# The order of TensorE's matmuls in the score step and the output step of a chunked gated attention

## The edit

In S, TensorE waits for both decayed k and decayed q before anything else. Then it makes the three score matmuls of the first head, the three transposes of k, and the three score matmuls of the second head; before, the transposes came first and the two heads alternated in the scores. In Y it waits for both masked heads at the start. Then it goes chunk by chunk, the state matmul and the two matmuls of scores times v; before, all state matmuls came first. The start flag is now set on the first matmul of each chunk. The count and the sizes of the matmuls are the same.

```diff
                 elif name == "S":
-                    pe.wait_ge(s_qkd, 2 * u + 1)
-                    for c in range(NCH):
-                        mm = pe.transpose(banks[2][:, c * R:(c + 1) * R], k_dm[0:R, c * CH:(c + 1) * CH],
-                                          ident[0:R, 0:R])
-                    mm.then_inc(s_kt, 1)
                     pe.wait_ge(s_qkd, 2 * u + 2)
-                    for c in range(NCH):
-                        at = slice(c * CH, (c + 1) * CH)
-                        for a in range(2):
-                            rows = slice(a * LANE, a * LANE + D)
+                    for a in range(2):
+                        rows = slice(a * LANE, a * LANE + D)
+                        for c in range(NCH):
+                            at = slice(c * CH, (c + 1) * CH)
                             mm = pe.matmul(banks[a][:, at], k_dm[rows, at], q_dm[rows, at], start=True, stop=True)
-                            if c == NCH - 1:
-                                mm.then_inc(s_sc, 1)
+                        mm.then_inc(s_sc, 1)
+                        if a == 0:
+                            for c in range(NCH):
+                                mm = pe.transpose(banks[2][:, c * R:(c + 1) * R], k_dm[0:R, c * CH:(c + 1) * CH],
+                                                  ident[0:R, 0:R])
+                            mm.then_inc(s_kt, 1)
...
                 elif name == "Y":
-                    pe.wait_ge(s_sm, 2 * u + 1)
+                    pe.wait_ge(s_sm, 2 * u + 2)
                     if i == 0 and f >= 2:
                         pe.wait_ge(s_yc, 2 * (u - 1))
-                    opened = False
                     for c in range(NCH):
-                        state = st_in(i, f, c)
-                        if state is None:
-                            continue
+                        at = slice(c * CH, (c + 1) * CH)
                         if c:
                             pe.wait_ge(s_st, NCH * u + c)
-                        at = slice(c * CH, (c + 1) * CH)
-                        pe.matmul(y_bank[0:R, at], state[0:R, :], q_dm[0:R, at], start=not opened, stop=False,
-                                  skip_group_check=True)
-                        opened = True
-                    pe.wait_ge(s_sm, 2 * u + 2)
-                    for c in range(NCH):
-                        at = slice(c * CH, (c + 1) * CH)
+                        state = st_in(i, f, c)
+                        if state is not None:
+                            pe.matmul(y_bank[0:R, at], state[0:R, :], q_dm[0:R, at], start=True, stop=False,
+                                      skip_group_check=True)
                         for a in range(2):
                             mm = pe.matmul(y_bank[a * LANE:a * LANE + D, at],
                                            v_tm[:, c, (2 * n + a) * D:(2 * n + a + 1) * D], sc_sb[:, a, at],
-                                           start=False, stop=True, skip_group_check=True)
+                                           start=state is None, stop=True, skip_group_check=True)
                     mm.then_inc(s_y, 1)
```

## What the kernel has to compute

```python
for t in range(S):                                   # B, H, S, D = 2, 8, 768, 48
    state = alpha[:, :, t, :, None] * state + einsum('bhd,bhe->bhde', k[:, :, t], v[:, :, t])
    y[:, :, t] = einsum('bhd,bhde->bhe', q[:, :, t], state)
x = y.transpose(0, 2, 1, 3).reshape(B * S, H * D)    # 1536 x 384
xn = x / sqrt(mean(x * x) + 1e-6) * rms_g
x = (silu(xn @ w_gate) * (xn @ w_val)) @ w_out
out = sum over e of p[:, e] * (relu(x @ w1[e]) @ w2[e])
```

## Baseline

| | before |
|---|---|
| median of 3 runs | 761.66 us (760.96 to 762.54) |
| profiled execution, its own time | 760.96 us |
| its span in the profile | 759.1 us |
| mean granted TensorE clock | 0.982 |
| PE busy | 725.5 us (96%) |
| DVE, ACT, POOL busy | 292.0, 177.2, 204.0 us |

### One profiled run, no edit

How to read it: one execution, slowest core, us unless ns; L and a number is a source line. 1 busy time by engine, 2 the same in 40 slices (tenths; PEclk the granted TensorE clock), 3 DMA queues, 4 the chain that set the end, 5 groups by cost and what they waited for, 6 DMA issues and landing times.

```text
span 759.1 us, 11735 instructions
## 1 busy us (share of the span) xinstructions
PE 725.5 (96%) x4398; PEld 705.5 (93%) x4398; DVE 292.0 (38%) x497; ACT 177.2 (23%) x346; POOL 204.0 (27%) x175
## 2 busy tenths in 40 slices
PE   4569999999999999999999999999999999999998
PEld 3449999899999999999999999999999999999998
DVE  6775655655565445312222222222222212221222
ACT  2543224323432234223111111111111111111111
POOL 3383741121112113865960008200074000000000
PEclk9778999999999999999999999999999999999999
DMA  9799316000701000220130003100021000000000
GB/s 172 175 158 160 82 41 106 1 9 5 122 0 51 1 1 0 85 83 1 48 118 0 0 0 107 60 0 0 0 83 41 0 0 0 0 19 12 31 31 31
DMA packets 71629, 34.84 MB, mean 46 GB/s; under 512 B 53808, under 2 KB 70576, under 8 KB 71600
## 3 DMA queue, kind: packets, MB, share of 16 engines
q1 hardware_dynamic: 71600, 34.44, 20.2%
HBM read 31.48 MB, written 2.36 MB: 45 GB/s over the span
## 4 chain that ended last, share of the span: by engine, by line
PE 86%; POOL 1%; DVE 0%; ACT 0%; issue 0%; DVEq 0%
PE hid_ps L893 15%; PE hid_ps L895 15%; PE hid_ps L894 15%; PE out_ps L900 12%; PE out_ps L902 12%; PE out_ps L901 12%; PE at_ps L934 1%; PE at_ps L980 1%; PE at_ps L948 1%; PE at_ps L973 1%; PE at_ps L958 1%; POOL hid_lo L550 1%; PE at_ps L940 0%; DVE act_sb L853 0%; ACT hid_hi L665 0%; PE at_ps L992 0%
## 5 line engine op out<-in xcount | busy, mean ns | idle before, releaser
L872 DVE SCALAR_TENSOR_TENSOR hid_lo<-hid_ps,hid_hi 128x384 fp32r<-128x384 f32 x128 | 71.4, 558 | 283.5 <-ACT hid_hi L684 283.5
L684 ACT ACTIVATE hid_hi<-hid_ps 128x384 fp32r<-128x384 f32 x128 | 63.0, 492 | 336.6 <-PE hid_ps L895 336.6
L550 POOL TENSOR_TENSOR hid_lo<-act_sb,hid_hi 128x384 fp32r<-128x384 f32 x48 | 50.6, 1054 | 199.1 <-ACT hid_hi L665 199.1
L893 PE MATMUL hid_ps<-x2h,w1h_even 128*128 x192 | 64.8, 338 | 0.0
L893 PE MATMUL hid_ps<-x2h,w1h_odd 128*128 x192 | 64.8, 338 | 0.0
L895 PE MATMUL hid_ps<-x2h,w1l_even 128*128 x192 | 64.7, 337 | 0.0
L895 PE MATMUL hid_ps<-x2h,w1l_odd 128*128 x192 | 64.7, 337 | 0.0
L902 PE MATMUL out_ps<-w2h_odd,hid_lo 128*128 128x384 f32 x192 | 64.7, 337 | 0.0
L902 PE MATMUL out_ps<-w2h_even,hid_lo 128*128 128x384 f32 x192 | 64.7, 337 | 0.0
L900 PE MATMUL out_ps<-w2h_odd,hid_hi 128*128 128x384 f32 x192 | 64.6, 336 | 0.0
L900 PE MATMUL out_ps<-w2h_even,hid_hi 128*128 128x384 f32 x192 | 64.6, 336 | 0.0
(11 more groups left out here) (172 smaller groups left out, 1507.3 us busy)
## 6 DMA issues: line engine op xcount, KB each, us to landing
stage<-in_moe_w_dram SPq DMA_DIRECT2D x32, 384.0 KB, 3.1
x<-in_alpha_dram SPq DMA_DIRECT2D x8, 288.0 KB, 3.8
stage<-in_moe_w_out_dram SPq DMA_DIRECT2D x4, 576.0 KB, 4.0
stage<-in_moe_w_gate_dram SPq DMA_DIRECT2D x8, 216.0 KB, 5.1
stage<-in_moe_w_val_dram SPq DMA_DIRECT2D x8, 216.0 KB, 4.1
a_tm<-in_alpha_dram SPq DMA_DIRECT2D x9, 192.0 KB, 5.0
k_tm<-in_k_dram SPq DMA_DIRECT2D x9, 192.0 KB, 5.4
q_tm<-in_q_dram SPq DMA_DIRECT2D x9, 192.0 KB, 4.8
```

Of the source, the lines that this page charges most:

```text
L550: pool.tensor_tensor(hid_lo[:, n % 2, :], act_sb[:, n % 2, :], hid_hi[:, n % 2, :].bitcast(F32), ALU.subtract).then_inc(s_hl, 1)
L684: act.activation(hid_hi[:, f % 2, :], hid_ps[f % 2][:, :], ACT.Relu).then_inc(s_eh, 1)
L872: dve.scalar_tensor_tensor(out=hid_lo[:, f % 2, :], in0=hid_ps[f % 2][:, :], scalar=0.0, in1=hid_hi[:, f % 2, :].bitcast(F32), op0=ALU.max ...
L893: pe.matmul(dst, ah, bh, start=(n == 0), stop=False)
```

## Forecast, written ahead of the run

TensorE was taken as the bound from the second quarter on, so twelve steps of +0.73 us land almost whole: 761.7 + 8.8 - 1.5 + 1 = 770.0, said as 769.0 us because some overlap may survive; range 764.0 to 772.5.

## On the chip

The edit cost 3.4% of the run time.

| | before | after |
|---|---|---|
| median of 4 runs | 761.31 us (760.28 to 762.54) | 787.41 us (786.84 to 788.66) |
| ratio, 95% interval | | 1.0343 (1.0328 to 1.0359) |
| span of the profiled execution | 759.1 us | 785.4 us |
| PE busy | 725.5 us | 755.3 us |
| first transposes of the second quarter's decay start | 66.75 us | 72.17 us |

The kernel became 26.1 us slower. The profile places it: 5.4 us before the second quarter's steps begin (66.75 to 72.17), 20.8 us in the stretch in which the attention steps are threaded through the feed-forward block (286.15 us long before, 306.93 after), and nothing in the experts (406.2 and 406.3 us).

The account below looks back on a forecast made before the run.

Parts of the forecast that it names:

- an overlap of neighbours: In S and Y, neighbouring matmuls alternating between partitions 0 to 47 and 64 to 111 run partly at once.
- the price of a score matmul alone: In S, without overlap each score matmul costs 0.233 us, so six cost about 1.40 us, +0.53 a step.
- two lost joints: In Y, a full-width state matmul between head pairs loses two joints, about 0.1 us each, +0.2 a step.
- The wait for the state: TensorE's 0.5 us wait for the state after 63 us, which interleaving was to hide.
- The first quarter: The latency-bound first quarter, where the fourth S step, Y and the normalisation were to add about 1 us.
- `hid_lo` waits: TensorE's waits for `hid_lo` after 63 us, 3.2 us; one or two may swallow about 1 us of the longer stream.
- The rival to the other side: In S and Y, small matmuls are cheap by themselves; steps keep their cost, about 761.0 us; no separate chance given.

## Afterwards

### Why the prediction was wrong

The prediction was 769.0 us with a range of 764.0 to 772.5, slower with a chance of 0.88; 787.41 us were measured against 761.31. The direction held, and so did the mechanism, an overlap of neighbours that the new order breaks up. The terms of the sum were too small or of the wrong sign. It added 8.3 us to the time before (770.0, said as 769); measured were 26.1. By the profiles the missing part is about 6.0 us in the score steps, 4.6 in the output steps, 4.4 in the first quarter and 3.1 in waits: the one for the state was to shrink and grew, those for `hid_lo` were to take up 1 us and did not.

**The main cause: score matmuls of the two heads overlapped only as neighbours.** With the changed score step alone the kernel took 778.22 us against 762.44. With the same late start and late transposes, but the heads alternating again, it took 762.02. So 16 us hang on where the second head's score matmuls stand (in them are the longer steps, the transposes between the heads, and the waits and the later first quarter that follow). In the profile, six alternating matmuls (48 input partitions each, 0 to 47 and 64 to 111) took 0.87 us, and three of one head take 0.86 us. Moving one of them to another PSUM bank left the 0.86 us. So a head's matmuls run beside the other head's and not beside their own. Why one head's are kept apart is open. The Trainium skill, page TensorE: Matmul & The Clock Gate, section The mechanism, says that a weight load overlaps a running matmul only when it goes to another row group. The trace agrees in that the records of alternating heads stand half as far apart as those of one head (0.87 / 12 = 0.073 us against 0.86 / 6 = 0.143). It does not show the loads' share, and the rule alone does not give the price: full-width state matmuls, whose loads go to the same rows each time too, stand only 0.110 us apart (four records in 0.44 us).

**The step that failed first: the price of a score matmul alone.** The prediction took 0.233 us, the price of a full-width state matmul, and so 1.40 us for six, +0.53. It is 0.287 us, so 1.72 us for six, +0.85. The transposes between the heads, for which it had no term, add two passages between matmuls of half and of full height, and take 0.44 us instead of 0.29. The whole stretch from the transposes of q to the chunk sums grew from 8.17 to 9.20 us: +1.03 a step, 12.4 us for twelve instead of 6.4. The estimate was taken from the wrong neighbour. If the two heads overlap wholly, six matmuls take the time of three, and 2 x 0.87 = 1.74 us was to be had from the 0.87 us of the six scores itself.

**The second: the passages in the Y step.** Predicted were +0.2 us a step for two lost joints; measured were +0.58 to 0.60, 7 us for twelve steps instead of 2.4. The prediction counted only the joints between pairs and left out that the state matmul behind a pair waits as well: 0.40 us instead of 0.22. The changed Y order alone took 770.48 against 762.44 us. With the state matmul one chunk ahead there are four passages instead of six (two before); the step costs +0.28 and the kernel takes 765.89. That halving speaks against the rival that a pair waits for the matmul that wrote the same PSUM columns, since no pair follows that matmul there. Nor is it the start flags that the change adds: that kernel sets one a step, as before, and its state matmul behind a pair takes 0.40 us too. The added cost is about 0.15 us a passage (0.60 / 4). The Trainium skill, page TensorEngine Tiling (Array Packing), section Key Properties, says that changing the tiling mode drains the engine. The trace agrees in that each passage costs time; it does not show a drain as such.

**The wait for the state: wrong sign.** Interleaving was to hide 0.5 us; the wait became 2.1. With the changed Y order alone it did vanish; with the changed S step alone it grew to 3.5 us. The timelines of VectorE, GpSimd and TensorE in the kernel after show why.

```profile
84.64 0.91 DVE L794 SCALAR_TENSOR_TENSOR st_mid<-st_sum,dec,own_head 112x96 f32<-112x96 f32 x1
...
85.52 2.63 POOL L496 TENSOR_TENSOR wol<-stage,woh 128x1152 fp32r<-128x1152 f32 x1
...
85.58 0.26 DVE L791 TENSOR_TENSOR st_sum<-at_ps,st_mid 112x96 f32<-112x96 f32 x1
...
85.87 2.39 DVE L794 SCALAR_TENSOR_TENSOR st_mid<-st_sum,dec,own_head 112x96 f32<-112x96 f32 x1
...
88.32 0.36 PE L970 MATMUL at_ps<-q_dm,st_mid 112*112 112x128 f32 x1 [1.07 <-DVEq L787]
```

A state update that has a median of 0.32 us takes 2.39: it starts 0.35 us after GpSimd's weight split and ends 0.11 us after it, and the third state matmul of that Y step starts then. The second long wait of the kernel stands behind such a pair too (an update of 2.39 us from 102.84, a split of 2.62 from 102.50). The sum just before the update (L791, 0.26 us), one input of which lies in PSUM, ran beside the same split and was not stretched. I read the longer wait as chance of position: with longer S steps the updates fall on other parts of the splits. No run moved the splits alone in these quarters. The Trainium skill, page SBUF — State Buffer, section Who interferes with whom, says that a VectorE instruction with two SBUF inputs contends with a GpSimd instruction that reads SBUF. The update has two, and the trace agrees.

**The first quarter: +1 us predicted, +5.4 found.** At the end of the quarter's last Y step TensorE is already 6.4 us late. The fourth pair's chunk sums (KV) start 2.7 us later (37.95 to 40.63). A state update stretched behind a split has a part in this, 2.38 us against 0.79 before: the transposes of k that wait for it start at 30.01 instead of 27.18 us. But with the splits held back, where they start at 28.28 and the clock stands at 0.50 from 20 us on, KV starts at 40.41, hardly earlier; how much of the 2.7 us is longer steps was not separated. The last three Y steps then take 3.6 us more: 5.99 us before (39.18 to 45.17), 9.61 after (41.99 to 51.60). Their first and last rows, before and after:

```profile
39.18 1.09 PE L973 MATMUL hid_ps<-x,st_mid 112*112 112x128 f32 x4
...
41.65 1.20 PE L973 MATMUL hid_ps<-x,st_mid 112*112 112x128 f32 x4
...
44.31 0.86 PE L980 MATMUL hid_ps<-sc_sb,v_tm 128*48 128x128 f32 x12
```

```profile
41.99 0.67 PE L973 MATMUL hid_ps<-x,v_tm 128*48 128x128 f32 x4
...
50.93 0.67 PE L973 MATMUL hid_ps<-sc_sb,v_tm 128*48 128x128 f32 x4
```

In them the clock differs too. In windows of the kernel before and of the one after (window, length, PE, PEld, DVE, ACT and POOL busy, granted clock, DMA share, GB/s):

```profile
36.00:42.00 6.00, 6.00 (x39) 4.88 (x38) 4.88 (x12) 3.75 (x8) 2.41 (x2) 0.50 0.87 243
42.00:46.00 4.00, 3.17 (x34) 2.31 (x33) 2.07 (x5) 3.45 (x8) 3.92 (x3) 0.91 0.33 82
46.00:52.00 6.00, 3.75 (x19) 3.48 (x20) 3.32 (x3) 2.59 (x4) 4.34 (x3) 0.80 0.88 198
```

```profile
36.00:42.00 6.00, 6.00 (x27) 4.93 (x26) 2.71 (x8) 2.77 (x6) 0.00 (x0) 0.50 0.91 274
42.00:46.00 4.00, 4.00 (x23) 2.43 (x22) 3.76 (x5) 1.42 (x4) 3.60 (x2) 0.50 0.05 17
46.00:52.00 6.00, 5.60 (x30) 2.71 (x29) 0.86 (x5) 2.62 (x6) 4.46 (x4) 0.50 0.52 123
```

Before (the first three lines), the granted clock rose from 0.50, which is 1.2 GHz, to a mean of 0.91 while the last Y steps ran; after, it stayed at 0.50 through all of them, although PE shows busy all the time. An estimate divides the 3.6 us: the first of the three steps before took 2.47 us (39.18 to 41.65) at 0.50, so three at that clock would take about 7.6 with the small matmul between them. The order then makes 2.0 us (7.6 to 9.6), the clock 1.6 (6.0 to 7.6).

The rest of the quarter adds little. From there to the last product of the normalisation (`x_nrm`, 57.15 and 63.98 us) it is 12.0 us before and 12.4 after; VectorE's instructions are stretched behind GpSimd's splits in both. With the splits held back in the changed kernel that product began at 61.17 us, but the last Y step ended at 51.39, as late as without. From the product to the second quarter's first transposes it is 9.6 us before and 8.2 after, since the first feed-forward matmuls before still ran at the low clock (0.63 from 61 to 64 us) and after at 1.00 from 67 us on. So 6.8 us of lateness end as 5.4.

**The sum as measured:** 12 x (1.03 + 0.58) = 19.3 us of longer steps, 1.6 us of wait and 5.4 us in the first quarter are 26.3 us; the spans differ by 26.3, the medians by 26.1. The one or two `hid_lo` waits that were to take up 1 us took up nothing (4.0 us in both kernels). The rival to the other side, that small matmuls are cheap by themselves, is refuted by the 0.86 us of one head alone.

### What to carry to other kernels

Before small matmuls are reordered, look for pairs whose records take clearly less than those of a full-width matmul of the same columns. Here that was a sign that they overlap because of their neighbour, and the price of one alone was the time of the whole pair, not that of a full-width matmul. Keep matmuls of different partition halves side by side, and keep blocks of one shape together; each passage between full and half width cost about 0.15 us here. An engine without idle time pays such losses in full: in the threaded stretch 19.3 us of longer steps and 1.6 us of wait came out as 20.8. What the order leaves alone costs nothing: a late start and late transposes with the heads still alternating took 762.02 against 762.44 us.

### What the hardware did that I had not expected

- A 48-partition score matmul by itself (0.287 us) takes longer than a 112-partition state matmul of the same 128 columns among its like (0.22 us).
- TensorE can be shown busy without a break and keep the lower clock: from 31 to 46 us of the kernel after, PE is busy the whole time at 0.50. With the changed S step alone the clock was 0.60 in the window from 42 to 46 us and 1.00 from 46 to 52; with the changed Y step alone it was 0.50 in both. In these profiled executions, one of each kernel, it was thus the interleaved Y order, not the longer S step, that went with the clock staying down. Why is open, and what it costs in all is not shown: of the eleven executions of the kernel after on record, six list a mean granted clock of 0.997 or more and took 785.97 to 788.66 us, and five list 0.967 to 0.978 and took 786.52 to 788.64.
